# The diagonal term of the attention tiles written by ScalarE instead of POOL

## The edit

POOL's two multiplications of 128x512 for each tile are taken out. ScalarE writes the same values with eight activations of 128x128 for each tile, each scaling `ident` by a column of `ruk`. In the blocks they stand in ScalarE's order behind the copy of the previous tile's outputs (for the first tile of a block, behind the square of slot 0), and ahead of the relu of the next slot. In the head, those of the first two tiles stand ahead of the first copy of outputs.

```diff
--- before.py
+++ after.py
@@ -353,18 +353,6 @@
                 nc.gpsimd.tensor_tensor(mine[:, 0], mine[:, 0], u_all[:], ALU.mult).then_inc(ru_done, 1)
                 pool.wait_ge(ru_done, i + 1)
                 nc.gpsimd.tensor_tensor(mine[:, 0], mine[:, 0], mine[:, 1], ALU.mult).then_inc(ruk_done, 1)
-                pool.wait_ge(ruk_summed, i + 1)
-                if early(i) and j == 0:
-                    pool.wait_ge(pool_ready, POOL_SETUP)
-                elif early(i):
-                    pool.wait_ge(att_done, max(j - 1, 0))
-                else:
-                    pool.wait_ge(att_done, i)
-                sums = ruk[:, j % 2].rearrange("p (q a) -> p a q", a=2)
-                for half in range(2):
-                    nc.gpsimd.tensor_tensor(attn_of(i, j)[half], ident[:].unsqueeze(1).to_broadcast([P, PAIRS, C]),
-                                            sums[:, half].unsqueeze(2).to_broadcast([P, PAIRS, C]), ALU.mult).then_inc(
-                                                diag_ready, 1)
                 if early(i) and j == 0:
                     pool.wait_ge(k_decay_ready, 1)
                 else:
@@ -438,10 +426,18 @@
                     act.wait_ge(y_stored, i * 32)
                 nc.scalar.activation(y_heads[0:KR], y_of(i, j), ACT.Copy).then_inc(y_copied, 1)
 
-            copy_y(0, 0)
-            for n in range(W1_EARLY):
-                copy_y(n + 1, n + 1)
-                w1_hi(n)
+            def diagonal(i, j):
+                act.wait_ge(ruk_summed, i + 1)
+                if early(i) and j == 0:
+                    act.wait_ge(pool_ready, POOL_SETUP)
+                elif not early(i):
+                    act.wait_ge(att_done, i)
+                for half in range(2):
+                    for q in range(PAIRS):
+                        h = 2 * q + half
+                        last = nc.scalar.activation(attn_of(i, j)[half][:, q], ident[:], ACT.Identity,
+                                                    scale=ruk[:, j % 2, h:h + 1])
+                    last.then_inc(diag_ready, 1)
 
             def xT_split(a):
                 act.wait_ge(x_loaded, (a + 1) * J * 16)
@@ -478,6 +474,8 @@
                     j, p = divmod(f - 1, TILE_SLOTS)
                     if attention and 0 <= j < J and p == TILE_SLOTS - 1:
                         copy_y((g + 1) * J + j, j)
+                    if attention and p == TILE_SLOTS - 1 and j + 1 < J:
+                        diagonal((g + 1) * J + j + 1, j + 1)
                     if not attention and 0 <= f - W2_SLOT < len(W2_CHUNKS):
                         w2_hi(f - W2_SLOT)
                     if not attention and f == FT1 - 2:
@@ -524,6 +522,14 @@
                 if in_range(t + 1, 0, NT - 1):
                     exponent(t + 1, 1 - par)
 
+            diagonal(0, 0)
+            diagonal(1, 1)
+            copy_y(0, 0)
+            for n in range(W1_EARLY):
+                if n + 2 < J:
+                    diagonal(n + 2, n + 2)
+                copy_y(n + 1, n + 1)
+                w1_hi(n)
             xT_split(0)
             block_of(0, True, True)
             with act.Fori(1, NB - 1) as g:
```

## What the kernel has to compute

```python
for t in range(S):
    cur = einsum('bhd,bhe->bhde', u * k[t], v[t])          # the diagonal term: only the token itself
    y[t] = einsum('bhd,bhde->bhe', r[t], state + cur)
    state = w * state + einsum('bhd,bhe->bhde', k[t], v[t])
x = relu(y @ w_in) ** 2 @ w_out                            # 384 -> 2048 -> 384
h = x @ w_in2                                              # 384 -> 1024
solu = h * softmax(h);  out = (layernorm(solu) * g) @ w_out2
```

## Baseline

| | before |
|---|---|
| median of 3 runs | 751.71 us (749.65 to 753.38) |
| the profiled execution's own time | 751.27 us |
| its span | 749.5 us |
| PE busy | 717.5 us (96%) |
| VectorE busy | 437.2 us (58%) |
| ScalarE busy | 269.2 us (36%) |
| POOL busy | 246.1 us (33%) |
| chain that ended last | PE 88%, DVE 4%, POOL 3%, DMA 1%, ACT 1% |

### Its profile

How to read it: one execution, slowest core, us unless ns; L and a number is a source line. 1 busy time by engine, 2 the same in 40 slices (tenths; PEclk the granted TensorE clock), 3 DMA queues, 4 the chain that set the end, 5 groups by cost and what they waited for, 6 DMA issues and landing times.

```text
span 749.5 us, 12205 instructions
## 1 busy us (share of the span) xinstructions
PE 717.5 (96%) x4426; PEld 595.1 (79%) x4426; DVE 437.2 (58%) x666; ACT 269.2 (36%) x417; POOL 246.1 (33%) x200
## 2 busy tenths in 40 slices
PE   6749999999999999999999999999999999999997
PEld 5537777777778777877777788888899999999997
DVE  5447876654555553555464545356776666666663
ACT  1124332422342223322242225244444444444443
POOL 5816652444416650566144421000111111111110
PEclk8559999999999999999999999999999999999999
DMA  8733542022312322033202211021000000000000
GB/s 207 246 105 87 170 144 85 2 76 75 93 55 63 84 73 73 5 106 99 84 0 73 73 32 67 0 71 43 1 21 22 21 21 21 21 21 29 23 22 32
DMA packets 33322, 47.75 MB, mean 64 GB/s; under 512 B 3344, under 2 KB 24976, under 8 KB 33296
## 3 DMA queue, kind: packets, MB, share of 16 engines
q1 hardware_dynamic: 30992, 41.11, 19.1%
q10 hardware_dynamic: 2304, 6.29, 2.5%
HBM read 37.95 MB, written 9.44 MB: 63 GB/s over the span
## 4 chain that ended last, share of the span: by engine, by line
PE 88%; DVE 4%; POOL 3%; DMA 1%; ACT 1%; issue 1%; SPq 0%; DVEq 0%; POOLq 0%
PE ps L742 17%; PE ps L744 15%; PE ps L743 15%; PE ps L844 13%; PE ps L883 9%; PE ps L887 4%; PE ps L763 3%; PE ps L870 3%; PE ps L783 3%; DVE relu L633 2%; PE ps L789 2%; PE ps L779 1%; DVE g_lo L636 1%; PE ps L733 1%; PE ps L734 1%; PE ps L737 1%
## 5 line engine op out<-in xcount | busy, mean ns | idle before, releaser
L365 POOL TENSOR_TENSOR attn<-ident,ruk 128x512 f32<-128x512 f32 x44 | 63.2, 1456 | 216.9 <-DVE ruk L597 216.9
L456 ACT ACTIVATE relu<-ps 128x512 f32<-128x512 f32 x96 | 57.2, 596 | 193.2 <-PE ps L744 181.8
L633 DVE TENSOR_TENSOR relu<-relu 128x512 f32<-128x512 f32 x96 | 79.7, 830 | 80.1 <-ACT relu L456 79.8
L742 PE MATMUL ps<-g_hi,wout_hi 128*128 128x512 f32 x270 | 111.2, 412 | 5.1 <-DVE g_lo L636 4.7
L744 PE MATMUL ps<-g_hi,wout_lo 128*128 128x512 f32 x270 | 105.8, 392 | 0.0
L743 PE MATMUL ps<-g_lo,wout_hi 128*128 128x512 f32 x270 | 105.6, 391 | 0.0
L742 PE MATMUL ps<-xT_hi,win_hi 128*128 128x512 f32 x270 | 105.5, 391 | 0.0
L743 PE MATMUL ps<-xT_lo,win_hi 128*128 128x512 f32 x270 | 105.3, 390 | 0.0
L744 PE MATMUL ps<-xT_hi,win_lo 128*128 128x512 f32 x270 | 105.2, 390 | 0.0
L636 DVE TENSOR_TENSOR g_lo<-relu,g_hi 128x512 fp32r<-128x512 f32 x96 | 93.5, 974 | 4.3 <-DVE relu L633 0.5
L392 POOL TENSOR_TENSOR rstd<-var,minus_half 128x1 f32<-128x1 f32 x24 | 13.2, 550 | 238.5 <-DVE var L688 238.5
(11 more groups left out here) (132 smaller groups left out, 1190.9 us busy)
## 6 DMA issues: line engine op xcount, KB each, us to landing
rkv<-tok SPq DMA_DIRECT2D x22, 576.0 KB, 5.1
rkT<-rk SPq DMA_DIRECT2D x44, 192.0 KB, 3.3
x_heads<-y_heads SPq DMA_DIRECT2D x48, 96.0 KB, 4.2
xT<-x_heads SPq DMA_DIRECT2D x24, 192.0 KB, 2.5
out<-rkv SPq DMA_DIRECT2D x24, 192.0 KB, 1.9
x2T<-w_in ACTq DMA_DIRECT2D x8, 384.0 KB, 5.4
x2T<-w_out ACTq DMA_DIRECT2D x8, 384.0 KB, 5.5
rkT<-w_in SPq DMA_DIRECT2D x3, 512.0 KB, 3.9
```

The source lines that it names most:

```text
L365: nc.gpsimd.tensor_tensor(attn_of(i, j)[half], ident[:].unsqueeze(1).to_broadcast([P, PAIRS, C]), sums[:, half].unsqueeze(2).to_broadcast( ...
L456: nc.scalar.activation(relu[:], ps[:, HB0 + f % 2], ACT.Relu).then_inc(h_bank_free, 1)
L633: nc.vector.tensor_tensor(relu2[:], relu[:], relu[:], ALU.mult).then_inc(relu_free, 1)
L742: nc.tensor.matmul(out_ap, w_hi, x_hi, start=first, stop=False)
```

## Timing with the edit

Run time went up by 10.3%.

| | before | after |
|---|---|---|
| median | 751.65 us (6 runs) | 828.90 us (6 runs) |
| ratio of the fast runs, 95% interval | | 1.1035 [1.1007, 1.1062] |
| span of the profiled execution | 749.5 us | 826.4 us |
| PE busy / not busy in the span | 717.5 / 32.0 us | 739.5 / 86.9 us |

The change costs 77 us, nearly six times the 13 us that were predicted. The two spans differ by 76.9 us. TensorE stands idle 54.9 us longer, and it is busy 22.0 us longer with the same 4426 matmuls, so many of these ran slower.

The account below looks back on a forecast made before the run. TensorE was taken to bound the six blocks, so only its waits cost: 10 us in blocks 1 to 4 plus 5 in block 0 minus 1 in the head gave 14 us, hence 765 us, range 750 to 778.

Parts of the forecast that it names:

- The step that failed: In the blocks, VectorE's remainder behind the late relu ends between 241.9 and 242.6 us; TensorE waits 0.3 to 1.0 us per tile.
- The term that was predicted: In blocks 1 to 4, the late relu makes TensorE wait 0.6 us in the mean for 16 tiles, about 10 us.
- Block 0, for which 5 us were counted: In block 0, where ScalarE and VectorE also split weights, 4 tiles cost about 1.2 us each, or 5 us.
- The head: Before block 0, POOL loses work on the chain of the first four tiles; 1 us gained.
- The way to the other side: Activations overlap at 0.2 us each, remainder unslowed, head and VectorE's port return 3 to 4 us: about 748 us; faster 0.14.

## Looking back

### Why the prediction was wrong

The prediction said 765 us, 13 us slower, and the kernel takes 829. It let the eight activations delay ScalarE's relu, the relu delay VectorE's square and remainder, and TensorE wait for the remainder. The direction was right, and so was that path. The size was wrong by a factor of nearly six.

- **Main cause of the measured time: the late square on VectorE runs into POOL's multiplications for a later tile.** With these three multiplications cut to one column the kernel takes 762.06 us, 66.8 us less, although the relu is as late; with them held back until the remainder is done, nothing left out, it takes 772.57 us. In the blocks 15 tiles, three for each of blocks 0 to 4, have activations that start only behind the outputs of the tile before and so make the relu late. In the trace after the change the square behind them takes 2.0 to 3.5 us in 13 of the 15, and 0.69 us undisturbed; in a 14th the remainder is caught instead (2.7 us), and behind the last tile POOL has nothing left to do. TensorE's waits for the remainder rise from 4.7 to 56.2 us.
- **The step that failed** was "VectorE's remainder then needs 0.69 us alone, as its square shows, or 1.41 us beside POOL": POOL was set against the remainder only, at the cost seen in the old order, and the square ahead of it was counted as undisturbed. The prediction shifted ScalarE and VectorE in time and left POOL where it was. But POOL, rid of the diagonal, starts its next work when a load lands, some 4.1 us behind a tile's outputs, and in the 13 tiles that is 0.4 to 0.9 us before the shifted square, which itself starts 4.8 us behind the outputs. The profile before gave what was needed: these loads are issued from 236.47 us on and land 3.3 us behind their issue, so near 240 us, while the prediction's own late relu put the square near 240.5. The same profile had the price: where POOL's multiplication was ahead of a square, that of the next slot, the square took 1.24 us and not 0.69, and once, in block 0, 2.95 us with a wait of 1.7 us behind it. The Trainium skill, page "SBUF — State Buffer", section "SBUF: two separate sides", says that a VectorE instruction with two inputs in SBUF and a GpSimd (POOL) instruction that reads SBUF exclude each other, and that the one that starts first keeps the shared ports to its end. The trace agrees: the square that began at 198.99 us, 0.67 us behind a POOL multiplication of 2.35 us, took 3.18 us.
- **A term was missing: TensorE's clock.** The prediction counted waits only. In the changed kernel 14 waits for the remainder last 2.9 to 4.4 us, and with each of them the granted clock fell to its lower level, 1.2 GHz. Behind the wait that ended at 203.72 us eight matmuls started some 0.43 us apart instead of 0.23, about 1.6 us in all. TensorE is busy 22.0 us longer with the same matmuls. Where those waits stay at 1.2 us or less (POOL's multiplications cut), the granted clock is 1.00 from 60 us on and PE is busy 713.5 us.
- **The term that was predicted held.** A late relu alone was to cost 0.6 us a tile in blocks 1 to 4. With POOL's multiplications cut those blocks take 2.1 to 2.4 us more than before, 0.7 to 0.8 us for each of three tiles; the first tile of a block, whose activations stand behind slot 0, does not pay (TensorE waits 0.02 us there), so 16 tiles were four too many. Block 0, for which 5 us were counted, then took 0.8 us less than before. The eight activations were put at 2.2 us and took 2.45: one takes 0.387 us, not 0.28, but they start 0.30 us apart. The Trainium skill, page "ScalarE: Activation LUTs", section "What ACT_TABLE_LOAD costs", gives 186 ns plus 0.833 ns an element, some 93 ns more for an operand per row, and an overlap of some 93 ns; an estimate from that page is 0.386 us for one and 2.4 us for eight, and the trace agrees.
- **The head had the wrong sign.** One microsecond of gain was counted; it lost 3.0 us, because the first tile's activations stand in ScalarE's order behind six weight loads (17.55 us instead of 14.08 on POOL). With those loads behind the activations block 0 began, in one run, at 47.53 us instead of 50.95.
- **The way to the other side** (no wait at all, about 748 us) was not open with the activations ahead of the relu. With them behind the relu and square of the next slot the kernel takes 752.43 us, equal to before within the noise. In its profile the head loses 3.7 us and the blocks take 0.9 us less than before, with ScalarE busy 325.7 us instead of 269.2: neither that work nor a freer POOL costs or pays much in the blocks by itself.

The shares, as far as runs separate them: 3 us head, about 8 us late relu in the blocks, and about 66 us collision with the clock that it drags down. The last figure is a little high, as the kernel with tiny multiplications also lost the small contention that the kernel before had. No run parts the collision's waits from the slow matmuls behind them; that 22.0 us are slow matmuls is read from the busy times.

### What to carry to other kernels

When a change shifts an instruction by a few microseconds, lay out what every other engine does in the window into which it moves, POOL above all when the shifted instruction is a VectorE one with two SBUF inputs; a small delay can cost several times its own length. Work given to an engine with slack must also stand, in that engine's order, behind whatever the bottleneck waits for next: here the same eight activations cost 77 us ahead of the relu and nothing behind it. And price a long wait of TensorE with the slow matmuls behind it.

### What the runs showed of the hardware that was not expected

The square does not always get in when the POOL instruction that held it ends. In the stretch at 198 us the square was passed over by POOL's next multiplication too (0.99 us) and finished 0.55 us behind that one. In a later tile, where POOL's next multiplication was itself held up by its load, the square finished 0.55 us behind the first (timeline after):

```profile
274.85 2.35 POOL L347 TENSOR_TENSOR rkT<-rkT,decay 112x1024 f32<-112x1024 f32 x1 [2.76 <-DMA rkT<-rk]
...
275.77 1.98 DVE L639 TENSOR_TENSOR relu<-relu 128x512 f32<-128x512 f32 x1 [3.00 <-ACT relu L452]
...
277.61 1.00 POOL L353 TENSOR_TENSOR rkv<-rkv,u_all 128x384 f32<-128x384 f32 x1 [0.40 <-DMA rkv<-tok]
```

Of the 13 squares that met POOL behind the activations, 7 took 3.1 to 3.5 us, and the POOL multiplication that went ahead of them 0.99 us; the 6 others took 2.0 to 2.3 us, in five of them with POOL's next multiplication not held up by its load but slowed, to between 1.3 and 1.45 us. What decides who goes first was not tried.
